# Routing and scattering tokens by groups of tiles, and the first expert slot beside the last tile

### What is the reference?

```python
mask = q_bucket[:, :, :, None] == k_bucket[:, :, None, :]
attn = softmax(where(mask, scale * q @ k.T, -1e9)) @ v       # 2 x 8 heads, 768 x 64
h = x @ w_in; solu = h * softmax(h)                          # 1536 x 512 -> 1024
x = ((solu - mu) / np.sqrt(var + 1e-06) * g_ln) @ w_out      # -> 1536 x 512
logits = x @ w_gate; e_idx = argmax(logits); gate_w = softmax(logits)[e_idx]
eom = sigmoid(x @ w_output_gate)
for e in range(8):                                           # 512 -> 1024 -> 512
    mask = e_idx == e
    out[mask] = gate_w[mask, None] * eom[mask, e, None] * (np.maximum(x[mask] @ w1[e], 0) @ w2[e])
```

### What was edited?

The table gets a fixed stretch of 1,536 rows for each expert, so that a token's row does not depend on the counts of other experts; 96 blank tiles are written in place of 19, the last 50 of them after attention. Tiles are routed and scattered in four groups (tiles 0 to 5, 6 to 8, 9 and 10, and 11), the first two of them beside the feed-forward tiles. After nine tiles expert 0's first slot is closed: its rows are loaded during the last tile, and its `up` runs on TensorE while tile 11 gets its logits and routing. The weights get four raw buffers in place of two; the loops over the tiles are unrolled; the copy `x2b` goes away (ScalarE writes `x2`); slot bases are looked up in a table. There is one slot more, and one more slot that may be skipped.

```diff
+GROUPS = ((0, 6), (6, 9), (9, 11), (11, 12))
+WIDE = max(b - a for a, b in GROUPS)
+LEAD = 1 << (WIDE - 1).bit_length() - 1
+CLOSED = 9
+CAP = B * S
+SLOTS = NT + E
...
+RARE = 4
...
-        rows = nc.dram_tensor("rows_by_expert", (SLOTS * P, ROW), F32, kind="Internal").ap()
+        rows = nc.dram_tensor("rows_by_expert", (E * CAP, ROW), F32, kind="Internal").ap()
...
-        raw, w = many("raw", w, 2, CHUNK)
+        raw, w = many("raw", w, 4, CHUNK)
...
+            def blanks(src, n, count):
+                sp.dma_start(rows[n * P:(n + count) * P, :].rearrange("(n p) c -> p n c", p=P),
+                             src[:, :].unsqueeze(1).broadcast_to([P, count, ROW])).then_inc(s_rows0, 16)
...
-                for n in range(2 * h, min(2 * h + 2, SLOTS)):
-                    sp.dma_start(rows[n * P:(n + 1) * P, :], empty[:, :]).then_inc(s_rows0, 16)
-            def weights(e, j, first):
+                if h < HEADS - 5:
+                    blanks(empty, 2 * h, 2)
+                elif h < HEADS - 1:
+                    blanks(empty, 22 + 6 * (h - HEADS + 5), 6)
+            def weights(e, j):
                 src = (w1[ds(e, 1)].rearrange("o (k p) n -> p (o k) n", p=P)[:, (j % 2) * KB // 2:(j % 2 + 1) * KB // 2, :]
                        if j < 2 else
                        w2[ds(e, 1)].rearrange("o (k p) n -> p (o k) n", p=P)[:, (j % 2) * FB // 2:(j % 2 + 1) * FB // 2, :])
-                if not (first and j < 2):
-                    sp.wait_ge(w_ready, 4 * e + j - 1)
-                sp.dma_start(raw[j % 2].rearrange("p (k n) -> p k n", k=(KB if j < 2 else FB) // 2),
-                             src).then_inc(w_ld[j % 2], 16)
+                sp.dma_start(raw[j].rearrange("p (k n) -> p k n", k=(KB if j < 2 else FB) // 2),
+                             src).then_inc(w_ld[j], 16)
             sp.wait_ge(s_fin, HEADS)
             sp.wait_ge(s_wl, PIECES)
+            sp.wait_ge(s_zero, 4)
+            for n in range(46, E * CAP // P, 10):
+                blanks(blank, n, 10)
             for j in range(4):
-                weights(0, j, True)
+                weights(0, j)
             for j in range(4):
-                if j == 2:
-                    for c in range(2):
-                        sp.wait_ge(x_ld[c], 16)
-                weights(1, j, False)
+                sp.wait_ge((w_even, w_odd)[j % 2], j // 2 + 1)
+                weights(1, j)
             with sp.Fori(2, E) as e:
                 for j in range(4):
-                    weights(e, j, False)
+                    sp.wait_ge(w_ready, 4 * e + j - 3)
+                    weights(e, j)
...
+            def turn_first():
+                pe.wait_ge(x_ld[0], 16)
+                pe.wait_ge(m_u, NT)
+                for k in range(KB):
+                    m = pe.transpose(PS[:, 3, k * P:(k + 1) * P], XS[0][:, k * P:(k + 1) * P], ident)
+                m.then_inc(e_xt, 1)
+            for n in range(NT):
+                b = n % 2
+                if 0 < n < NT - 1:
+                    hidden(n + 1, 1 - b, 0, False)
+                if n > 0:
+                    turn_x2(n - 1, 1 - b)
+                turn_ln(n, b, n == 0)
+                if n < NT - 1:
+                    hidden(n + 1, 1 - b, 1, n == 0)
+                if n == GROUPS[0][1] + 1:
+                    ranks(0)
+                if n == GROUPS[1][1] + 1:
+                    ranks(1)
+                if n > 0:
+                    logits(n - 1, 1 - b)
+                if n == 0:
+                    pe.wait_ge(s_fin, HEADS)
+                if n < NT - 1:
+                    project(n, b, range(FB))
+            project(NT - 1, 1, range(5))
+            ranks(2)
+            project(NT - 1, 1, range(5, FB - 1))
+            turn_first()
+            project(NT - 1, 1, range(FB - 1, FB))
...
+            for done in (w_even, w_odd):
+                pe.wait_ge(done, 1)
+            up(0, 0, 0, range(2))
+            turn_x2(NT - 1, 1)
+            up(0, 0, 0, range(2, KB))
+            logits(NT - 1, 1)
+            up(0, 1, 0)
+            ranks(3)
+            turn_h(0, True)
+            for done in (w_even, w_odd):
+                pe.wait_ge(done, 2)
+            down(0, 0, 0, True, range(6))
+            turn_rows(1, 1, False)
+            down(0, 0, 0, True, range(6, FB))
...
+                y, a = fac[:, t], one[:, t]
+                dve.wait_ge(r_root, g + 1)
+                link(dve.reciprocal(y, a))
+                link(dve.tensor_tensor(y, y, rs_all[:, t], ALU.mult))
+            def picks(g):
+                t, n = of(g)
+                dve.wait_ge(m_L, t.stop)
+                link(dve.tensor_reduce(mx[:, t], L[:, t, 0:E], AX.X, ALU.max))
+                link(dve.tensor_tensor(eq[:, t, :], L[:, t, 0:E], over(mx[:, t], E), ALU.is_equal))
+                link(dve.tensor_tensor(own[:, t, :], eq[:, t, :], exps(n), ALU.mult))
+                link(dve.tensor_reduce(cand[:, t], own[:, t, :], AX.X, ALU.min))
+            def marks(g):
...
+            def finds(g):
+                t, n = of(g)
+                oh = ohp[:, LEAD:LEAD + n, :]
+                link(dve.tensor_tensor(eq[:, t, :], rank[:, 0:n, :], top[:, :].unsqueeze(1).broadcast_to([P, n, E]), ALU.add))
+                beside(dve.tensor_tensor(top[:, :], top[:, :], rank[:, n, :], ALU.add))
+                link(dve.tensor_tensor(eq[:, t, :], eq[:, t, :], oh, ALU.mult))
+                link(dve.tensor_reduce(rowf[:, t], eq[:, t, :], AX.X, ALU.add))
+                dve.tensor_copy(rowi[:, t], rowf[:, t]).then_inc(r_row, 1)
+                if GROUPS[g][1] == CLOSED:
+                    link(dve.tensor_scalar(top[:, 0:1], top[:, 0:1], float(P), None, ALU.max))
...
+            def low_first(j):
+                high, low = parts_of(0, j)
+                dve.wait_ge(w_high, j + 1)
+                dve.tensor_tensor(low, raw[j], words(high), ALU.subtract).then_inc(w_even, 1)
+            dve.wait_ge(s_fin, HEADS)
+            dve.tensor_copy(x2[:, :, DM + 1:DM + 2].rearrange("p n o -> p (n o)").bitcast(U32),
+                            cst[:, C_TOK:C_TOK + NT]).then_inc(r_tok, 1)
+            beside(dve.tensor_copy(top[:, :], cst[:, C_ORG:C_ORG + E]))
+            for n in range(NT):
+                b = n % 2
+                if n > 0:
+                    x2_turned(n - 1, 1 - b)
+                if n == 8:
+                    weighs(0)
+                if n > 1:
+                    dve.wait_ge(m_o, n - 1)
+                dve.wait_ge(m_evA, n + 1)
+                dve.tensor_tensor(two_banks(lnl[b]), PS[:, 4:6, :], two_banks(words(lnh[b])),
+                                  ALU.subtract).then_inc(m_evD, 1)
+                if n == 8:
+                    finds(0)
+                if n == 10:
+                    spreads(1)
+                if n > 0:
+                    got_logits(n - 1)
+                if n == 7:
+                    ranked(0)
+                if n == 10:
+                    ranked(1)
+                if n < NT - 1:
+                    soft(n + 1, 1 - b, {6: lambda: picks(0), 7: lambda: spreads(0), 9: lambda: picks(1),
+                                        10: lambda: finds(1)}.get(n))
+                if n == 4:
+                    shifts(0)
+                if n == 5:
+                    scales(0)
+                if n == 6:
+                    marks(0)
+                if n == 7:
+                    shifts(1)
+                if n == 8:
+                    scales(1)
+                if n == 9:
+                    marks(1)
+                    shifts(2)
+                if n == 10:
+                    weighs(1)
+                    shifts(3)
+                    low_first(0)
+                    scales(2)
+            picks(2)
+            marks(2)
+            low_first(2)
+            spreads(2)
+            scales(3)
+            ranked(2)
+            finds(2)
+            dve.wait_ge(e_xh, 1)
+            dve.tensor_tensor(xsl, PS[:, 3, :], words(xsh), ALU.subtract).then_inc(e_xtev, 1)
+            x2_turned(NT - 1, 1)
+            weighs(2)
+            got_logits(NT - 1)
+            picks(3)
+            marks(3)
+            spreads(3)
+            ranked(3)
+            finds(3)
+            weighs(3)
...
+            link(dve.tensor_tensor(off[:, :], off[:, :], cst[0:1, C_AT:C_AT + SLOTS], ALU.add))
+            dve.tensor_copy(bai[:, :], off[:, :]).then_inc(r_base, 1)
+            dve.wait_ge(e_evA, 1)
+            dve.wait_ge(x_sc[0], 16 * CLOSED)
+            dve.tensor_tensor(two_banks(hTl), PS[:, 2:4, :], two_banks(words(hTh)), ALU.subtract).then_inc(e_evD, 1)
...
+            for n in range(NT):
+                b = n % 2
+                if n < NT - 2:
+                    take(n + 2, b, False)
+                if n > 1:
+                    act.wait_ge(m_o, n - 1)
+                act.wait_ge(m_t, 2 * n + 2)
+                fn(two_banks(lnh[b]), PS[:, 4:6, :], ACT.Copy).then_inc(m_evA, 1)
+                if n in (5, 8, 10, 11):
```

(193 more changed lines are left out.)

294 lines of the change are left out of this document (155 added, 139 removed).

### What does the profiler show before the change?

One profiled execution on the slowest core, in us unless ns is written; L12 is line 12 of the kernel. 1 busy time (PEld: TensorE's weight loads), 2 busy tenths in 40 slices (PEclk: granted clock), 3 DMA queues, 4 the chain that ended last, 5 costly groups with the idle time before them and its releaser, 6 DMA issues.

```text
span 661.9 us, 9750 instructions
## 1 busy us (share of the span) xinstructions
PE 582.4 (88%) x2886; PEld 435.8 (66%) x2887; DVE 402.9 (61%) x557; ACT 259.1 (39%) x403; POOL 269.0 (41%) x188
## 2 busy tenths in 40 slices
PE   3789999999999999999999986019999999999994
PEld 1556565565556567888888874007887888888773
DVE  3748888898889557566656663633265465455511
ACT  1254546454545532222222243124245455464410
POOL 4378888788797963222422234630001000100101
PEclk9999999999999999999999997559999999999997
DMA  6789596696672003000000003377156655755400
GB/s 186 168 225 229 136 256 166 180 238 159 168 172 82 12 1 128 0 1 0 0 0 0 0 1 127 133 243 261 40 166 222 225 163 199 255 169 185 141 4 31
DMA packets 39266, 83.90 MB, mean 127 GB/s; under 512 B 7485, under 2 KB 10429, under 8 KB 39232
## 3 DMA queue, kind: packets, MB, share of 16 engines
q1 hardware_dynamic: 31376, 71.04, 36.1%
q10 hardware_dynamic: 5616, 6.12, 3.6%
q0 software_dynamic: 2240, 6.31, 2.5%
HBM read 52.09 MB, written 12.35 MB: 97 GB/s over the span
## 4 chain that ended last, share of the span: by engine, by line
PE 73%; ACT 5%; DVE 5%; issue 5%; DMA 4%; ACTq 3%; POOL 2%; SPq 2%; DVEq 0%; POOLq 0%
PE PS L504 9%; PE PS L492 5%; PE PS L663 4%; PE PS L665 4%; PE PS L664 4%; PE PS L472 4%; PE PS L493 4%; PE PS L644 4%; PE PS L645 4%; PE PS L646 4%; PE PS L577 3%; PE PS L579 3%; PE PS L578 3%; PE PS L535 3%; PE PS L537 3%
## 5 line engine op out<-in xcount | busy, mean ns | idle before, releaser
L1037 ACT ACTIVATE at_PT<-PS 128x384 f32<-128x384 f32 x192 | 85.0, 491 | 105.1 <-PE PS L493 104.5
L1250 POOL TENSOR_TENSOR at_acc<-at_acc,at_PT 128x768 f32<-128x768 f32 x64 | 107.9, 1687 | 10.5 <-ACT at_PT L1037 5.1
L962 DVE TENSOR_TENSOR at_W<-at_raw,at_W 128x2048 f32 (+1 forms) x30 | 67.8, 2289 | 68.1 <-ACT at_W L1105 65.3
L729 DVE TENSOR_REDUCE sb_nm<-PS 128x1 f32<-128x768 f32 x96 | 90.2, 955 | 23.3 <-PE PS L472 19.0
L1325 POOL DMA_INDIRECT out<-at_yb,sb_to x16 | 15.8, 985 | 204.5 <-DVE at_yb L974 204.5
L1105 ACT ACTIVATE at_W<-at_raw 128x2048 f32 (+1 forms) x32 | 60.1, 1909 | 57.6 <-issue 31.0
L492 PE MATMUL PS<-at_A,at_B 102*128 102x384 f32 x192 | 75.4, 393 | 7.8 <-ACT at_PT L1037 7.8
L504 PE MATMUL PS<-at_PT,at_V 128*64 128x385 f32 x384 | 69.0, 493 | 2.2 <-ACT at_PT L1037 2.2
L493 PE MATMUL PS<-at_A,at_B 128*128 128x384 f32 x192 | 67.0, 349 | 0.0
L1280 POOL TENSOR_TENSOR at_cn<-at_eb,sb_mv 128x1024 f32<-128x1024 f32 x12 | 22.7, 1894 | 108.8 <-DVE sb_mv L787 108.8
L472 PE MATMUL PS<-at_B,at_A 76*128 76x384 f32 x192 | 57.5, 388 | 6.8 <-DMA at_B<-at_HB 4.8
(11 more groups left out here) (154 smaller groups left out, 1096.2 us busy)
## 6 DMA issues: line engine op xcount, KB each, us to landing
at_raw<-w SPq DMA_DIRECT2D x32, 1024.0 KB, 5.6
at_A<-at_H SPq DMA_DIRECT2D x32, 192.0 KB, 2.6
at_B<-at_H SPq DMA_DIRECT2D x28, 192.0 KB, 3.7
rows_by_expert<-at_empty SPq DMA_DIRECT2D x19, 257.0 KB, 5.4
at_XS<-rows_by_expert ACTq DMA_DIRECT2D x17, 256.0 KB, 2.6
at_stg<-w_solu SPq DMA_DIRECT2D x16, 256.0 KB, 4.2
at_V<-vP SPq DMA_DIRECT2D x16, 192.0 KB, 3.9
at_Re<-qT SPq DMA_DIRECT2D x4, 384.0 KB, 5.0
```

Of the source, the lines that this page charges most:

```text
L729: dve.tensor_reduce(nm[:, col:col + 1], slot(h, j), AX.XY, ALU.max, negate=True).then_inc(s_nm, 1)
L1037: fn(PT[:, kt, g, 0:HALF], PS[:, STB + g, 0:HALF], ACT.Exp, scale=SCALE).then_inc(s_exp, 1)
L1250: pool.tensor_tensor(total, PT[:, 0, :, 0:HALF] if kt == 1 else total, PT[:, kt, :, 0:HALF], ALU.add).then_inc(s_acc, 1)
```

### How long did it take before?

| | before |
|---|---|
| time, median of 3 | 663.95 us (663.53 to 664.04) |
| span of the profiled execution | 661.9 us |
| PE busy | 582.4 us, 88% |
| DVE / POOL / ACT busy | 402.9 / 269.0 / 259.1 us |
| DMA moved | 83.90 MB; HBM written 12.35 MB |

### Faster or slower?

Faster: a run takes 1.4% less time than it did.

| | before | after |
|---|---|---|
| time, median | 663.84 us (663.53 to 664.04) | 654.58 us (653.69 to 656.86) |
| ratio, 95% interval | | 0.9862 (0.9842 to 0.9882) |
| span of the profiled execution | 661.9 us | 652.1 us |
| HBM written | 12.35 MB | 32.62 MB |

The account below looks back on a forecast made before the run. TensorE bounds the kernel until 385 us, then starves for rows. 22 us at the second slot's start, plus some 4 in the slots, less 1 to 2 beside full tiles, is about 24.5: 639.5 us, between 631 and 650.

Parts of the forecast that it names:

- TensorE starves after 385 us: After the full tiles: TensorE busy for only 20.94 of the next 57.6 us; the change shortens this without ending it.
- The step that failed first: Around tile 11: tiles 6 to 8 scattered near 397 to 401, ScalarE waiting in order, last projection near 406 to 415.
- The step that failed second: Behind the second slot's start near 440: some 4 us gained in the slots, 1 to 2 lost beside full tiles.
- wider buffers and a better clock in the slots: Slots behind the second slot's start: two more raw buffers and a shorter fall of the clock may give some 4 us.
- the small operations beside the tiles: Full tiles: small operations added there take 1 to 2 us back.
- 22 us of gain at the second slot's start: Second slot starts near 440, not 455.48, with 6.5 us of work already done: 455.5 - 440 + 6.5.
- work already done: Before the second slot: the first slot's turn and `down`, eight transposes and 24 matmuls, estimated at 6.5 us.
- the strongest way to be wrong: Small operations and 96 blank tiles delay each of 12 tiles 2.3 us: 27 us back, near 667 us; slower 0.05.

### Why the forecast gain of 24.5 us came out at 9.3

**The main cause: two waits in the new order around the last tile cost 11.8 us.** The forecast was right that TensorE starves after 385 us for want of routed rows, that the change takes some of this away, and that ScalarE would wait in order for the scatter of tiles 6 to 8. The changed kernel's ScalarE stands 14.46 us in this first wait, evicts tile 11's transposes only at 409.35, and TensorE idles 10.75 us ahead of the last projection, where it had idled 1.70 before. With the same wait in SyncE's list the kernel took 647.8 us in place of 654.6; with the first slot closed after six tiles in place of nine, so that nothing is waited for, 649.2. The second wait comes from GpSimd: while it makes the low parts of two weight chunks, VectorE cannot finish a small operation. In the changed kernel an operation on 16 columns lasts 4.55 us beside one chunk, where the next one takes 0.16, and TensorE waits 3.30 us for the first slot's rows. With the first wait removed by closing after six tiles, the operation lasts 9.71 us beside both chunks, and TensorE waits 5.70 us for what follows. With both waits removed, by closing after six tiles and making these parts on VectorE, the kernel took 642.8 us, inside the forecast range.

The two hide each other. Removing the first alone gave 6.7 us (SyncE's list) or 5.4 (six tiles), removing the second alone 1.4 us, which its interval does not tell from nothing, and removing both 11.8 us. The traces agree, counted from tile 10's turn for its logits to the second slot's turn of the hidden layer, so that the start of the kernel stays out: 61.2 us in the changed kernel, 55.9 and 55.7 without the first wait, 60.0 without the second, 49.7 without both.

These 11.8 us cannot be set straight against the 15.1 us by which the forecast missed, since the forecast had booked some of the first wait itself. Where its sum failed is told next: 5.5 us up to the second slot's start, 9.2 us behind it (14.7 us in the spans of the traces).

**The step that failed first: the size of ScalarE's wait.** The forecast put the scatter of tiles 6 to 8 at 397 to 401 and the last projection at 406. The scatter ran on GpSimd from 397.4 to 402.3, nearly as forecast, but landed near 408.4, six microseconds later; the projection began at 411.75. Without the wait it begins 6.1 us after tile 10's turn, which would be near 401 in the trace of the changed kernel. That a landing takes this long could be read before: here is the last scatter in the chain of work that ended last (the profile's list of what each step waited for), before and after.

```profile
434.30 6.13 DMA rows_by_expert<-at_x,sb_rowi
```

```profile
401.32 7.03 DMA rows_by_expert<-at_x,sb_rowi
```

The first load of expert 1's weights starts at 398.92 in the trace after, beside the scatter of tiles 6 to 8. In the same trace the scatters of tiles 0 to 2 and 3 to 5, with no weights loaded beside them, land 4.8 and 4.7 us after their issue (medians of three), and those of tiles 6 to 8 after 7.0 to 8.8 us. That the load made them late fits this, but no run moved the load, so it is not shown. The second slot then started at 445.5 and not at 440: 5.5 us of the miss, of which 1.3 us stand at tile 10's turn already.

**The step that failed second, and by more: what comes after the second slot's start.** The forecast added 4 us for wider buffers and a better clock in the slots and took off 1 to 2 for the small operations beside the tiles, so that 22 us of gain at the second slot's start would end as 24.5. In the spans, 16.5 us of gain at the second slot's start (455.5 - 445.5, and 6.5 for work already done) become 9.8 at the end. The two traces place the 6.7 us: 2.0 by the turn of the second slot's hidden layer, where TensorE waits 1.62 us for the third slot's rows; 3.2 from there to the sixteenth slot; and 1.5 after the last scatter of results, which is issued 11.3 us earlier than before while the end comes 9.8 earlier.

The 3.2 us in the slots belong to a term that the forecast had put at nothing: the base of each slot, which ScalarE looks up in a table. With bases from the loop counter the fourteen periods from the second slot to the sixteenth took 171.6 us; with lookups they took 176.0 in the changed kernel and 174.9 to 177.2 in five kernels edited from it; before the change, 172.8. So the lookups cost 4.4 us, and all else in these slots, buffers and clock together, gave 1.2 us where the forecast had 4. The clock had little to give there: the granted clock from 470 to 640 us was 1.00 before and 0.99 after. By time alone the gain of the loop counter was not told apart (653.3 against 654.6 us). The longer tail is in the changed kernel and in all six kernels edited from it: from the issue of the last scatter of results to the end they take 6.9 to 7.4 us, the kernel before 5.7. Why stays open.

**The four buffers.** They are worth 3.7 us: with two, the kernel took 658.2. But in the one trace with two buffers, of a run of 661.85 us, most of the loss lies ahead of the slots: 66.7 us against 61.2 from tile 10's turn to the second slot's turn of the hidden layer. The fourteen later periods took 177.2 us against 176.0.

**What was feared and did not come:** 96 blank tiles in place of 19 and the small operations do not hold the full tiles up by the 27 us that the forecast named as the strongest way to be wrong. TensorE is busy in all of the 95 us up to 385, and tile 10's turn for its logits comes 1.3 us later than before (394.9 against 393.6), which is less than it varies among the runs with the change (393.7 to 397.5).

**VectorE's wait and the Trainium skill.** The blocked operations (9.71, 9.09 and 4.55 us) have both their inputs in SBUF, and GpSimd's chunks read SBUF as well. The Trainium skill, "SBUF — State Buffer", section "Who interferes with whom", says that two such instructions contend, and that the one that comes second stands still until the first is done. The traces agree on the standing still: beside the chunk that began at 415.57 and ended at 420.51, the operation that began at 416.00 ended at 420.55. But the 9.71 us go beyond one instruction: the operation, begun beside a scatter, started 0.64 us before the first of two chunks of about 4.5 us, and outlasted both.

### What carries over to other kernels?

When work is moved beside a full stage, write down each engine's list in order: a wait put in front of an eviction stops every engine behind that eviction, and a wait for a DMA belongs in the list of an engine that has nothing to do meanwhile. Cost the wait by the landing, not by the issue. After one wait is removed, look at the trace again before adding up the gains, since a second one may stand right behind it.

### What did the runs show of the hardware?

- A VectorE operation that started at 402.00, beside GpSimd's last scatter, ended at 411.71, after both of the GpSimd chunks that followed (402.64 to 411.67): it did not get its turn between the two.
- It works the other way, too: a scatter instruction of GpSimd lasts 0.96 us, but 2.31 us (397.44 to 399.75 after) when VectorE makes a low part of 2.28 us from two SBUF inputs (396.61 to 398.89) at the same time.
- A scatter's rows land later than its instruction ends: 4.7 and 4.8 us after the issue with no weights loaded beside it, 7.0 to 8.8 us with a load beside it (tiles 0 to 8 after; whether the load is the cause was not tried).
- In the idle of 10.75 us the granted clock fell to 0.50, the lower of the two levels (1.2 GHz), and the matmuls behind it were 0.43 us apart (0.50 from 411.8 to 414.9); later they were 0.23 us apart, at 2.4 GHz (1.00 from 415.2 to 419.9). The first `up` took 7.8 us at 1.00 in the profiled run after, and 10.5 us in the run with bases from the counter, because there the clock was 0.50 up to 430.9 and rose in its midst.
